# Attention, experts and FFN on one core: first q and k by tiles, other order of loads, splits and transfers

**Profile.** One profiled execution on the slowest core, in us unless ns is written; L12 is line 12 of the kernel. 1 busy time (PEld: TensorE's weight loads), 2 busy tenths in 40 slices (PEclk: granted clock), 3 DMA queues, 4 the chain that ended last, 5 costly groups with the idle time before them and its releaser, 6 DMA issues.

```text
span 1017.3 us, 18019 instructions
## 1 busy us (share of the span) xinstructions
PE 990.1 (97%) x7108; PEld 878.8 (86%) x7108; DVE 411.2 (40%) x889; ACT 231.5 (23%) x545; POOL 423.3 (42%) x326
## 2 busy tenths in 40 slices
PE   7989879999999999999999999999999999999998
PEld 6767668889889898989989989999999999999997
DVE  3567854312222222213222255545445445355333
ACT  4767611111111111111111121111111211111111
POOL 3158977992845739192855729101001001000000
PEclk9999979999999999999999999999999999999999
DMA  9599877763453717163442433200101111000000
GB/s 184 124 211 245 270 256 247 244 205 111 140 181 95 226 63 206 71 186 115 125 145 90 148 105 124 64 32 21 42 31 41 42 30 41 31 1 1 32 1 31
DMA packets 125879, 115.94 MB, mean 114 GB/s; under 512 B 64913, under 2 KB 93521, under 8 KB 125809
## 3 DMA queue, kind: packets, MB, share of 16 engines
q1 hardware_dynamic: 106368, 75.36, 27.4%
q10 hardware_dynamic: 13680, 20.75, 6.2%
q0 software_dynamic: 5760, 18.88, 5.7%
HBM read 75.90 MB, written 39.06 MB: 113 GB/s over the span
## 4 chain that ended last, share of the span: by engine, by line
PE 88%; POOL 4%; DMA 3%; SPq 1%; DVE 1%; issue 1%; ACT 1%; ACTq 0%; POOLq 0%
PE PS L1647 21%; PE PS L1630 21%; PE PS L1767 20%; PE PS L1751 19%; PE PS L1614 2%; POOL x_sorted L715 1%; POOL W L694 1%; PE PS L1434 1%; PE PS L1510 1%; POOL W L684 1%; PE PS L1692 1%; PE PS L1473 1%; PE PS L1489 1%; DMA k_later<-in_k_dram 1%; SPq L504 1%
## 5 line engine op out<-in xcount | busy, mean ns | idle before, releaser
L1647 PE MATMUL PS<-W,hs_room 128*128 128x512 f32 (+1 forms) x960 | 245.0, 398 | 0.2 <-DVE hs_room L1215 0.2
L1630 PEld LDWEIGHTS PS<-xs,W 128*128 128x128 f32 x1536 | 230.8, 189 | 10.7 <-issue 0.2
L1630 PE MATMUL PS<-xs,W 128*128 128x256 f32 (+2 forms) x1536 | 239.9, 306 | 0.0
L1767 PE MATMUL PS<-W,gs 128*128 128x512 f32 x864 | 217.0, 395 | 0.9 <-DVE gs L1365 0.9
L1751 PE MATMUL PS<-x2s,W 128*128 128x384 f32 x1152 | 216.6, 337 | 0.0
L1751 PEld LDWEIGHTS PS<-x2s,W 128*128 128x128 f32 x1152 | 201.2, 188 | 7.2
L684 POOL TENSOR_TENSOR W<-stage,ones_f 128x1024 fp32r<-128x1024 f32 (+1 forms) x100 | 147.7, 1486 | 138.5 <-PE PS L1647 135.7
L1647 PEld LDWEIGHTS PS<-W,hs_room 128*128 128x128 f32 (+1 forms) x960 | 172.1, 186 | 34.9 <-DVE hs_room L1215 0.4
L1767 PEld LDWEIGHTS PS<-W,gs 128*128 128x128 f32 x864 | 161.2, 188 | 31.8 <-issue 1.6
L694 POOL TENSOR_TENSOR W<-stage,W 128x1024 fp32r<-128x1024 f32 (+1 forms) x100 | 185.6, 1864 | 5.9
L1215 DVE SCALAR_TENSOR_TENSOR hs_room<-PS,hs_room 128x256 fp32r<-128x256 f32 (+2 forms) x128 | 61.9, 484 | 291.7 <-ACT hs_room L911 291.7
(11 more groups left out here) (134 smaller groups left out, 576.5 us busy)
## 6 DMA issues: line engine op xcount, KB each, us to landing
stage<-in_moe_w_dram SPq DMA_DIRECT2D x64, 512.0 KB, 4.6
x_sorted<-zeros SPq DMA_DIRECT2D x7, 1280.0 KB, 7.6
y_sorted<-y_sb ACTq DMA_DIRECT2D x33, 256.0 KB, 3.3
x_in<-x_sorted ACTq DMA_DIRECT2D x31, 256.0 KB, 4.1
vD<-in_v_dram SPq DMA_DIRECT2D x72, 64.0 KB, 3.7
out_dram<-o_sb SPq DMA_DIRECT2D x18, 256.0 KB, 2.1
stage<-in_moe_w_in_dram SPq DMA_DIRECT2D x8, 512.0 KB, 4.0
stage<-in_moe_w_out_dram SPq DMA_DIRECT2D x8, 512.0 KB, 3.6
```

The lines of the kernel that those rows point to most:

```text
L1630: last = nc.tensor.matmul(HP_[:, c % 2, 0:n], W[:, par, 0, b, at:at + P], xs[part][:, a, kd, 0:n], start=start, stop=(kd == KD - 1 and (a, ...
L1647: last = nc.tensor.matmul(Y[0:n, first + t, :], hs[:, c % 2, a, t * P:t * P + n], W[:, par, 1, b, c * DM:(c + 1) * DM], start=(c == 0 and ...
L1767: last = nc.tensor.matmul(OP[:, tt, :], gs[:, c % 2, a, tt * P:(tt + 1) * P], W[:, 1, c // FC, b, at:at + DM], start=(c == 0 and (a, b) == ...
```

**Timings so far.**

- time, median of 3: 1018.84 us (1018.44 to 1019.17)
- the profiled execution: 1019.02 us, span 1017.3 us
- TensorE busy (matmuls): 990.1 us, 97%
- VectorE, ScalarE, GpSimd busy: 411.2, 231.5, 423.3 us
- TensorE busy in 0 to 25, 25 to 125, 125 to 150 us: 18.4 of 25, 90.8 of 100, 19.4 of 25
- granted clock in 10 to 15, 125 to 150 us, rest of 125 on: 0.66, 0.78, 1.00
- expert 0's first twelve products, and the next twelve: 4.03 us, 2.28 us
- longest single wait of TensorE in the first 330 us: 4.1 us, for x_in from x_sorted

**Reference program.**

```
# q, k, v [4, 8, 576, 64]; N = 4*576 = 2304 tokens, D = 512, E = 8 experts, F = 1024
scores = q @ k.T / 8;  mask = (0 <= row - col < 64);  attn = softmax(where(mask, scores, -1e9))
x = (attn @ v), heads side by side: [2304, 512]
noisy = x @ w_gate + log1p(exp(x @ w_noise)) * noise
top2 = the two largest of noisy per token; weights = softmax of these two
x = sum over the two of weight * (relu(x @ w1[e]) @ w2[e])
h = x @ w_in                              # [2304, 2048]
out = (h * clip(h + 3, 0, 6) / 6) @ w_out # [2304, 512]
```

**Modification.** Chunk 0 of q and k is loaded and turned by tiles (one tile, all heads) rather than by halves of the heads, and the scores of tile 0 come before the turn of tile 1. Item 2 is turned into two banks of its own (5 and 6). The first tile of v is loaded from ScalarE's queue, the gate tables from GpSimd's. GpSimd splits three chunks in the attention stage instead of five, and one between the eight transfers of lot 2, in pieces of 128 columns instead of 256, with the transfer first; the copies of the last tiles are spread over this. Chunks 4 and 5 are split by GpSimd behind that, and chunks 6 and 7 by ScalarE and VectorE during expert 0. Tiles 4 and 5 are sent in one iteration, and tile 6 one iteration earlier.

```diff
--- before.py
+++ after.py
@@ -85,8 +85,10 @@
 
-    FIRST_AT = (4, 6, 8, 10, 12, 13, 14, 15)
-    SPLIT_AT = (7, 8, 11, 12, 13)
+
+    FIRST_AT = (4, 6, 8, 10, 12, 13, 14)
+    SPLIT_AT = (7, 8, 11)
+    BESIDE = 2
 
@@ -95,7 +97,7 @@
 
-    SCATTER_AT = {8: 0, 9: 1, 10: 2, 12: 3, 13: 4, 14: 5, 15: 6}
+    SCATTER_AT = {8: (0,), 9: (1,), 10: (2,), 12: (3,), 13: (4, 5), 14: (6,)}
     CHUNKS = N // CT
...
@@ -416,13 +425,15 @@
 
-            return SC[:, item_buf(n), side, :].rearrange("p (h s r w) -> p h r s w", h=2, s=2, r=TK)[:, h, r]
+            return item_bank(n, side).rearrange("p (h s r w) -> p h r s w", h=2, s=2, r=TK)[:, h, r]
 
         def moved_from(n, side):
-            return SC[:, item_buf(n), side, :].rearrange("p (h s m) -> p h s m", h=2, s=2)
+            return item_bank(n, side).rearrange("p (h s m) -> p h s m", h=HP if n < 2 else 2, s=2)
 
         def ring(n, side):
 
+            if n < 2:
+                return qkT[:, :, side, :, n, :]
             c, hh = divmod(n, 2)
@@ -474,6 +485,13 @@
             return 2 * FC * e + FC * part + c
+
+        def load_v_block(eng, t, s):
+            b, i = half(t, s)
+            for x in range(2):
+                eng.dma_start(vD[WIN * x:WIN * (x + 1), t % RV, s, :, 0:D],
+                              v[b].rearrange("(h x) r d -> x r h d", x=2)[x, i * WIN:(i + 1) * WIN])\
+                    .then_inc(v_full[t % RV], 16)
 
@@ -494,16 +512,15 @@
                             .then_inc(raw_full[raw_slot(c)], 16)
+                if c % 2 == 0 and not crossed(c):
+
+                    sp.sem_inc(raw_full[raw_slot(c)], 32)
 
             def load_v(t):
                 if t >= RV:
                     sp.wait_ge(out_full, t - RV + 2)
                 for s in range(2):
-                    b, i = half(t, s)
-                    for x in range(2):
-                        sp.dma_start(vD[WIN * x:WIN * (x + 1), t % RV, s, :, 0:D],
-                                     v[b].rearrange("(h x) r d -> x r h d", x=2)[x, i * WIN:(i + 1) * WIN])\
-                            .then_inc(v_full[t % RV], 16)
+                    load_v_block(sp, t, s)
 
@@ -522,18 +539,15 @@
             both = ((0, q), (1, k))
-            for hh in range(2):
-                for r in range(TK):
+            for r in range(TK):
+                for hh in range(2):
                     sp.dma_start(q_raw[:, 0, r, DM // 2 * hh:DM // 2 * (hh + 1)].rearrange("p (h d) -> p h d", d=D),
                                  q[0, HP * hh:HP * (hh + 1), r * P:(r + 1) * P, :].rearrange("h p d -> p h d"))\
-                        .then_inc(raw_first[hh], 16)
+                        .then_inc(raw_first[r], 16)
             load_qk(1, both)
             load_qk(2, both)
-            load_v(0)
+            load_v(1)
             load_qk(3, both)
-            load_v(1)
-            for n, w in enumerate((wg, wn)):
-                sp.dma_start(wgn[:, :, n * E:(n + 1) * E], w.rearrange("(k p) e -> p k e", p=P)).then_inc(s_small, 16)
             load_v(2)
@@ -546,7 +560,7 @@
                     sp.dma_start(noise_sb[:], noise.rearrange("(t p) e -> p t e", p=P)).then_inc(s_small, 16)
-                for c in range(SCH):
+                for c in range(SCH - 1):
                     if FIRST_AT[c] == T:
@@ -583,7 +597,8 @@
                 sp.wait_ge(x_loaded[j], 16)
-            load_expert(1, 0, QCH)
+            load_first(SCH - 1)
+            load_expert(1, 0, QCH - BESIDE)
             for n in range(len(ZERO_AT), ZERO_PARTS):
...
@@ -716,6 +731,9 @@
 
+            for n, w in enumerate((wg, wn)):
+                nc.gpsimd.dma_start(wgn[:, :, n * E:(n + 1) * E], w.rearrange("(k p) e -> p k e", p=P)).then_inc(s_gates, 16)
+
             pool.wait_ge(m_all, 5)
@@ -737,34 +755,39 @@
                 keep_x(T - 2)
-                if T in SCATTER_AT:
-                    scatter(SCATTER_AT[T], 0)
+                transfers = [(t, k) for t in SCATTER_AT.get(T, ()) for k in range(2)]
+                if transfers:
+                    scatter(*transfers[0])
                 if T in SPLIT_AT:
                     first_there(SPLIT_AT.index(T))
                     split_hi(0, SPLIT_AT.index(T), PIECES)
-                elif T in SCATTER_AT:
-                    pause()
-                if T in SCATTER_AT:
-                    scatter(SCATTER_AT[T], 1)
+                for t, k in transfers[1:]:
+                    if T not in SPLIT_AT:
+                        pause()
+                    scatter(t, k)
                 if T in SPLIT_AT:
                     split_lo(0, SPLIT_AT.index(T), SPLIT_AT.index(T) + 1, PIECES)
 
+            kept = max(SCATTER_AT) - 1
             c = len(SPLIT_AT)
             first_there(c)
-            for n in range(2 * PIECES):
-                if n < PIECES:
-                    split_hi(0, c, PIECES, n, n + 1)
-                else:
-                    split_lo(0, c, c + 1, PIECES, n - PIECES, n - PIECES + 1)
+            for n in range(2 * LOTS[FIRST_LOT][1]):
                 scatter(LOTS[FIRST_LOT][0] + n // 2, n % 2)
-            for c in range(len(SPLIT_AT) + 1, SCH):
+                split_hi(0, c, 2 * LOTS[FIRST_LOT][1], n, n + 1)
+                if n % 4 == 3:
+                    keep_x(kept)
+                    kept += 1
+            split_lo(0, c, c + 1, PIECES)
+            keep_x(kept)
+            kept += 1
+            for c in range(len(SPLIT_AT) + 1, SCH - BESIDE):
                 first_there(c)
                 split_hi(0, c, PIECES)
                 split_lo(0, c, c + 1, PIECES)
-                if c == len(SPLIT_AT) + 1:
-                    for t in range(max(SCATTER_AT) - 1, TILES - 1):
-                        keep_x(t)
-            keep_x(TILES - 1)
+                keep_x(kept)
+                kept += 1
+            assert kept == TILES
+            pool.sem_inc(w_half, BESIDE)
             for t in range(LOTS[FIRST_LOT + 1][0], TILES):
@@ -863,9 +886,13 @@
             nc.scalar.preload_act_table_set("natural_log_exp_and_others")
+
+            load_v_block(act, 0, 0)
             move_first(0)
+            load_v_block(act, 0, 1)
             move_first(1)
             exps(0)
+            move_pt(0, 0)
             move_first(2)
@@ -886,7 +913,7 @@
                     route(n, 0)
-                if T < TILES:
+                if 1 <= T < TILES:
                     move_pt(T, 0)
@@ -951,6 +978,11 @@
 
+            def beside_hi(c):
+                act.wait_ge(stage_full[c % STAGES], 16 * (c // STAGES + 1))
+                at = slice((c - QCH) * CH, (c - QCH + 1) * CH)
+                nc.scalar.copy(W[:, 0, 1, 0, at], stage[:, c % STAGES, :]).then_inc(beside_half, 1)
+
             def out_hi(c):
@@ -965,6 +997,8 @@
                         route(NB - 1, 2)
+                    if first and c in (2, 3):
+                        beside_hi(SCH - BESIDE + c - 2)
                     if c == 1 and not first:
...
@@ -1173,8 +1207,8 @@
             move_second(0)
+            row_max(0)
             move_second(1)
-            row_max(0)
             row_max(1)
@@ -1215,6 +1249,14 @@
 
+            def beside_lo(c):
+
+                at = slice((c - QCH) * CH, (c - QCH + 1) * CH)
+                dve.wait_ge(w_ready, c)
+                dve.wait_ge(beside_half, c - (SCH - BESIDE) + 1)
+                nc.vector.tensor_tensor(W[:, 0, 1, 1, at], stage[:, c % STAGES, :], W[:, 0, 1, 0, at].bitcast(F32),
+                                        ALU.subtract).then_inc(w_ready, 1)
+
             def move_y(e, j):
@@ -1299,6 +1341,9 @@
                     h_lo(e, 0, c)
+                    if first and c == 3:
+                        for n in range(SCH - BESIDE, SCH):
+                            beside_lo(n)
 
@@ -1417,21 +1462,25 @@
                 c, hh = divmod(n, 2)
-                if c == 0:
-                    pe.wait_ge(raw_first[hh], 64)
-                elif hh == 0:
+                if hh == 0:
                     pe.wait_ge(raw_full[raw_slot(c)], up(raw_count(c), i, 8 * (3 - c % 2)))
-                if n >= 2:
-                    pe.wait_ge(sc_act, up(max(n - AHEAD, 0) + 1, i))
-                if n == AHEAD:
-                    pe.wait_ge(ld_act, AHEAD)
-                    pe.wait_ge(ld_dve, AHEAD)
+                if n >= AHEAD:
+                    pe.wait_ge(sc_act, up(n - AHEAD + 1, i))
                 carried(i)
                 for side in range(2):
                     for h in range(2):
                         at = (2 * hh + h) * P
                         for r in range(TK):
                             last = nc.tensor.transpose(turned(n, side, h, r), raw_place(c, side)[:, r, at:at + P], ident[:])
+                last.then_inc(ld_full, 1)
+
+            def turn_tile(r):
+
+                pe.wait_ge(raw_first[r], 64)
+                for side in range(2):
+                    for h in range(HP):
```

(33 more changed lines are left out.)

**Predicted.** TensorE, busy 97% of the span, bounds the kernel; the change acts on the first 150 us, about 21 us idle. Terms 2.5 + 3.0 + 1.5 - 0.3 = 6.7 us gave 1012.1 us; predicted 1012 us, range 1008 to 1015.5.

**Effect.** The edit hardly moved the run time (-0.25%).

The changed kernel takes 1015.58 us (median of 11 runs, 1013.74 to 1019.26), the kernel before 1018.44 us (11 runs): a ratio of 0.9975, 95% interval 0.9965 to 0.9984. Forecast were 6.7 us and 1012 us, with 1008 to 1015.5 as the range; the median lies just above it.

The account below looks back on a forecast made before the run.

Parts of the forecast that it names:

- The start: First probabilities at the attention stage's start: tile 0 turned alone and spare banks for item 2 save 2.5 us.
- The transfers: End of the attention stage: eight GpSimd transfers start earlier and closer, the last 3.0 us earlier, TensorE nearly free of waiting.
- The clock: First twelve products of expert 0, 4.03 us before: less idle time keeps the granted clock up, gaining 1.5 us.
- The two chunks on ScalarE and VectorE: Split chunks moved from GpSimd to ScalarE and VectorE: a cost of perhaps 0.3 us.
- The strongest way to a slower kernel that I named: Expert 0's products held up by moved chunks or by chunks 4 and 5 ready later: about 1021 us, slower given 0.03.

**Why the direction was right and the size was not.**

**Main cause.** The whole measurable gain comes from the new start of the attention stage. With the start of before put back into the changed kernel, the time was 1017.98 us, against 1018.56 us of the kernel before measured beside it (ratio 0.9994, 0.9985 to 1.0003); with the new start the changed kernel takes 1015.58 us (ratio 0.9975). So all the rest, forecast at 3.0 + 1.5 - 0.3 = 4.2 us, gave 0.6 us, between a loss of 0.3 and a gain of 1.5. In the traces the denser transfers of lot 2 gain 1.65 us at the last transfer and give 1.25 of it back before expert 0's second twelve products.

**The start, forecast 2.5 us: right in size.** The forecast rested on tile 0's scores ahead of tile 1's turn and on banks of its own for item 2. The start is worth 2.4 us between the medians, 1.9 by the ratios. The second tile's exponentials began at 19.57 and 19.69 us in the two kernels with the old start and at 16.59 to 17.37 in the six with the new one, and the lead was not lost in the 100 us of attention that follow (lot 2's first transfer at 110.18 in the changed kernel, 114.60 with the old start). The run that put the old start back also put back the queues of v and of the gate tables, so the shares of the parts are not shown.

**The transfers, forecast 3.0 us: the step that failed.** The forecast was that eight denser transfers would end 3.0 us earlier and that TensorE would then hardly wait. It had two faults.
- The gain itself was 1.65 us: with the old start in the changed kernel the last transfer started at 126.42, before at 128.07. From the start of VectorE's cast of the slots to the first transfer I took 0.37 us (113.33 to 113.7); with GpSimd idle and waiting for them it was 114.60 - 113.67 = 0.93, and the cast came at 113.67 rather than 113.33. So the first transfer was 0.30 us earlier, not 1.2, and 0.30 is within the chance of single traces. The pieces of 128 columns took 0.41 us, not 0.35, for a spacing of 1.60 us instead of 1.53, so that the eight starts spanned 11.82 us, before 13.17.
- "TensorE is then nearly free of waiting" was wrong; it waited 6.78 us for VectorE's logits. The change puts two and a half chunks of splits in one run behind the transfers, and I asked only whether the chunks would be ready, not what VectorE does while GpSimd works without a break. Two products with both inputs in SBUF, 0.43 us before, took 6.50 us, until a gap of 0.08 us in GpSimd's run. With GpSimd kept waiting until they were done, they took 1.10 us. The Trainium skill, "SBUF — State Buffer", section "Who interferes with whom", says that a VectorE instruction with two SBUF inputs contends with a GpSimd instruction that reads SBUF, and that the second to issue is blocked. The trace agrees on which instructions suffer: a copy from PSUM by VectorE beside the same splits took 0.16 us, as in the kernel before. The second product's block outlasted ten GpSimd instructions in a row; why it did not get in between two of them, as other products did, stays open.

**The landing, not in my sum.** I used the old 3.2 us from the last transfer's start to the issue of x_in. It became 5.16 us. Two zero fills of y_sorted (1.8 MB) lie beside the transfers. Before, the second was issued at 116.40 and landed 10.8 us later, 0.9 us ahead of the last transfer's start. In the changed kernel it is issued at 112.72 and lands 11.1 us later, 1.9 us after that start. With the fills elsewhere the issue of x_in came 2.85 to 2.86 us after the last transfer's start. The fills are not free elsewhere either: behind the attention stage the kernel took 1019.94 us, at 40 and 47 us (with GpSimd's wait) 1019.75 us. So the issue of x_in lost 1.9 us to DMA work for which none of the other two places tried was cheaper.

**The two losses overlap, so curing one brings nothing.** With only the hold cured, by making GpSimd wait, the time was 1015.39 us: TensorE waited 4.00 us for x_in instead, and the first twelve products took 3.85 us at a lower granted clock. With the fills moved alone, x_in was issued 2.3 us sooner and the first turn came no sooner (9.49 us after the last transfer, 9.48 in the changed kernel). With both, the second twelve products came 2.2 us sooner after the last transfer, 14.47 instead of 16.63, though this kernel lost more behind the attention stage and took 1020.37 us.

**The clock, forecast 1.5 us: came, and more, by luck.** Expert 0's first twelve products fell from 4.03 to 2.24 us, 1.8 us. I counted on that because TensorE would be less idle; it was more idle, 6.78 us at one stretch, where before it had waited 0.76 and then 4.15. In the kernel with the least idle time there, waits of 1.10 and 1.48 us, the twelve took 3.27. Counting from the last transfer, the first turn came 3.47 us later than before (9.48 against 6.01) and the second twelve products only 1.20 later, so 2.3 us were won back in between.

**The two chunks on ScalarE and VectorE, forecast a cost of 0.3 us: none seen.** TensorE was busy 25.00 of 25 us from 150 to 175. In 175 to 200 it lost 0.9 us more than before (23.91 against 24.82), with a wait of 1.09 us for expert 1's first rows. No run separated what delays that load, and it was not in my sum.

The strongest way to a slower kernel that I named, products held up by late chunks, did not occur.

**What to carry to other kernels.**

When work is moved to the engine beside VectorE, look at what VectorE does in that stretch: here two small products stood in the path of TensorE and were held by it. When two transfers or waits end close together, price both: taking away one uncovers the other. And a filler transfer that lay harmless beside a slow sequence may overlap the end of a faster one; shift the new times against everything else that is in flight.

**What the runs showed of the hardware.**

A pair of VectorE products of 128x24 elements with two SBUF inputs took 6.49 to 6.54 us, instead of 0.43, in all three kernels where GpSimd's copies and splits ran on without a break beside it, and each time the hold ended in the 0.08 us between two of GpSimd's groups. In the three kernels where GpSimd was made to wait, the pair took 1.02 to 1.17 us and ended 0.05 us after GpSimd's last copy. So six of six ended at a pause of GpSimd. A pause is not always needed: the first product of each pair, and in the changed kernel two later products (0.37 and 0.45 us), ended 0.04 to 0.05 us after one GpSimd instruction did, with the next already under way. What made the second product of the pair different stays open, and short pauses between the pieces as a cure are not shown: in the run meant for them the pair and the pieces did not meet.

The granted clock did not follow the length of the wait in a simple way. The three kernels with the hold (TensorE idle 6.8 us) ran the first twelve products in 2.24 us each time. The kernel with GpSimd's wait alone, idle 4.00 us before the first turn, needed 3.85, the one before, idle 4.15, 4.03; the one in which GpSimd waited and the fills came behind the attention stage, idle 1.48, still needed 3.27. The windows of the changed kernel, then those of the kernel with the wait (busy us of PE, PEld, DVE, ACT and POOL, PEclk, DMA share, GB/s):

```profile
126.00:128.00 2.00, 0.00 (x0) 0.00 (x0) 2.00 (x1) 0.00 (x0) 2.00 (x4) 0.84 0.02 6
128.00:130.00 2.00, 0.00 (x0) 0.00 (x0) 1.54 (x2) 0.00 (x0) 1.92 (x4) 0.50 0.90 276
130.00:135.00 5.00, 4.43 (x32) 3.51 (x32) 2.82 (x8) 2.00 (x4) 5.00 (x9) 0.58 0.59 155
135.00:140.00 5.00, 4.57 (x32) 3.97 (x33) 4.47 (x17) 1.36 (x3) 4.56 (x7) 1.00 0.38 110
```

```profile
128.00:130.00 2.00, 0.00 (x0) 0.00 (x0) 0.00 (x0) 0.22 (x1) 2.00 (x5) 0.81 0.26 94
130.00:135.00 5.00, 4.00 (x28) 3.12 (x28) 1.66 (x4) 1.88 (x4) 4.92 (x8) 0.50 0.52 152
135.00:140.00 5.00, 4.76 (x24) 4.47 (x24) 4.20 (x14) 0.91 (x3) 4.92 (x9) 0.55 0.55 175
```

The clock was back at 1.00 (2.4 GHz) by 135 us in one and stayed near 0.5 (1.2 GHz) for most of the next 5 us in the other, though TensorE took up its work within 0.4 us of the same time. One part of this can be read off. In the changed kernel the clock fell while TensorE was still idle (0.84 in 126 to 128 us, 0.50 in 128 to 130), and TensorE took up its work at 130.55, so some 3 us of the low clock cost it nothing. In the other it fell in 128 to 130 us (0.81), with 1.6 us of idle time left. The Trainium skill, "TensorE: Matmul & The Clock Gate", section "What's actually happening", explains the two levels by how busy the engine has been recently. Both traces agree in that the fall came in idle time, at 127 and 129 us. Why the low level also lasted longer in the second kernel stays open.
